# The last down products by tile of tokens: outputs transposed from the accumulators and stored in four pieces by two queues

## The chip, the cores and the metric

The kernel runs on one core of one Trainium2 chip. The time of a run is the device time in microseconds; a kernel's time is the median of its runs. The profiled execution is one such run with the hardware profiler on.

## What is computed

```python
def _attn_ref(q, k, v, tau):            # q, k, v: 2 x 6080 x 256, fp32
    qn = q / (np.linalg.norm(q, axis=1, keepdims=True) + 1e-06)
    kn = k / (np.linalg.norm(k, axis=1, keepdims=True) + 1e-06)
    s = kn.transpose(0, 2, 1) @ qn / tau
    a = softmax(s)                      # over the last axis
    return v @ a
def _moe_ref(x, w_in, w_out):           # 12160 tokens, 256 -> 2048 -> 256
    r = np.maximum(x @ w_in, 0.0)
    return (r * r) @ w_out
# out = _moe_ref(_moe_ref(attn, w_in1, w_out1), w_in2, w_out2)
```

The softmax is written in one line here. The attention matrix is only 256 x 256 for each of the two batches, and the kernel folds it into the first layer's `w_in`. Nearly all of the work is the two layers of up product, squared ReLU and down product.

## The kernel before

All matrices of channels lie with channels on the 128 partitions and tokens along the free dimension. Each layer is cut into 12 units (`LAYER`), 24 in all (`UNITS`). A unit is two tiles of tokens, t = 0 and t = 1, of 512 tokens each, and of 480 each in the last unit of a batch (`width`), so the very last unit has tiles of 480. A unit is worked in 8 periods (`QUADS`), each for one slice of the 2048 hidden channels, 192 periods in all (`PERIODS`). In a period the up product of a 2 x 2 block of (hidden half, tile of tokens) is made in seven products `p1` to `p7` in the manner of Strassen, each of three matmuls of split operands (high x high, high x low, low x high). ACT and DVE turn them into the four blocks of g = relu(h)^2, split into `gh` and `gl`: G11 and G21 belong to the tile t = 0 (the two hidden halves), G12 and G22 to the tile t = 1.

The down products `d11`, `d21` (tile 0) and `d22`, `d12` (tile 1) multiply these by the two halves `d` of the 256 output channels and add into four PSUM banks, which are `y_ps[d, t]` = bank 3 + 2t + d. They belong to the period before the one whose up products run: in the PE's program of period k the products `p` of k and the down products of k - 1 are interleaved. At k = 192 (`PERIODS`) there are no up products left, and only the 24 matmuls of `d11`, `d22`, `d21` and `d12` of period 191 remain, in this order.

Each engine's program is written out by hand in its own block, in order, and the engines meet at semaphores. At the end of a unit ACT copies the accumulators from PSUM to the SBUF tile `xf` (`take_y`: for t = 0 after `d21`, for t = 1 after `d12`, two copies each). In the second layer DVE then transposes each 32 x 32 block of these copies within `xf` (`make_out`, L829, two transposes for each t), and SP stores the result (`store_out`, L281). The store of one t is 8 DMAs: one for each group `a` of 32 partitions and each `d`, whose contiguous runs are 32 channels of one token, or 128 bytes. For the last unit this stands behind the loop over the periods in each engine's program:

```python
            take_y(UNITS - 1, 1)          # ACT; t = 0 was taken in period 192
            ...
            make_out(UNITS - 1, 0)        # DVE
            make_out(UNITS - 1, 1)
            ...
            store_out(UNITS - 1, 0)       # SP
            store_out(UNITS - 1, 1)
            sp.wait_ge(out_stored, 256 * LAYER)
```

The last line is the wait for all stores; the program ends with it. DVE makes the low parts `gl` of the last period (L760, `g_low`) in the order G22, G21, G12, behind `add12` (L774) and its `square` (L787); ACT makes the high parts (`high`, L546). ACT issues no DMA in this kernel.

Of the kernel before, what the change touches and what calls it, by code (L numbers as in the profile page):

```python
# [5 lines left out]
def attention_and_two_mlps(nc, q, k, v, tau, w_in1, w_out1, w_in2, w_out2, out):  # L6
# [65 lines left out]
    with ctx:  # L72
# [3 lines left out]
        def sem(name):  # L76
            return ctx.enter_context(nc.semaphore(name))
# [86 lines left out]
        d11_done, d12_done, d22_done, d21_done = sem("d11_done"), sem("d12_done"), sem("d22_done"), sem("d21_done")  # L164
        y0_taken, y1_taken, y_stored = sem("y0_taken"), sem("y1_taken"), sem("y_stored")
        out_ready, out_stored = sem("out_ready"), sem("out_stored")
        chain = sem("chain")


# [32 lines left out]


        SOFT = (PAIRS - 1) * QUADS

        block = ctx.enter_context(nc.Block())

        @block.sync
        def _(sp):
# [66 lines left out]
            def store_out(u, t):  # L276
                sp.wait_ge(out_ready, 2 * (u - LAYER) + t + 1)
                n = width(u)
                for a, d, dst in blocked(outs, u, t):
                    src = xf[a * SQ32:(a + 1) * SQ32, 4 + 2 * t + d, 0:n].rearrange("p (n c) -> p n c", c=SQ32)  # L280
                    sp.dma_start(dst, src).then_inc(out_stored, 16)  # L281
# [16 lines left out]
            for step in range(PERIODS + 1):  # L298
# [26 lines left out]
                j = o_chunk(step + 2)  # L325
                if j is not None and j >= QUADS:
                    load_o(j)
            store_out(UNITS - 1, 0)
            store_out(UNITS - 1, 1)
            sp.wait_ge(out_stored, 256 * LAYER)  # L330

        @block.gpsimd
# [11 lines left out]
        def _(pe):  # L344
# [71 lines left out]
            def d21(Q):  # L416
                c = Q % QUADS
                pe.wait_ge(g21_lo, Q + 1)
                down(Q, G21, 1, 0, 0, False, c == QUADS - 1)
                down(Q, G21, 1, 0, 1, False, c == QUADS - 1).then_inc(d21_done, 1)  # L420

            def d12(Q, d):
                c = Q % QUADS
                if d == 0:
                    pe.wait_ge(g12_lo, Q + 1)
                mm = down(Q, G12, 0, 1, d, False, c == QUADS - 1)
                if d == 1:
                    mm.then_inc(d12_done, 1)

            def raw_logits(m, hi, lo):  # L430
# [82 lines left out]
                mm.then_inc(qk_used, 1)  # L513
            transpose_probs(0)
            fold(0)
            for k in range(PERIODS + 1):
                up, dn = k < PERIODS, k > 0
                if up:
                    p1(k)
                    p2(k)  # L520
                if dn:
                    d11(k - 1)
                beside(k)
                if up:
                    p6(k)
                    p5(k)
                if dn:
                    d22(k - 1)
                if up:
                    p7(k)  # L530
                if dn:
                    d21(k - 1)
                    d12(k - 1, 0)
                if up:
                    p4(k)
                if dn:
                    d12(k - 1, 1)
                if raw_half(k) is not None:
                    raw_logits(raw_half(k), *raw_parts(k))
                if up:  # L540
                    p3(k)

        @block.scalar
        def _(act):
# [174 lines left out]
            for k in range(PERIODS + 1):  # L719
                up, dn = k < PERIODS, k > 0  # L720
                u, p = divmod(k, QUADS)
                if dn:
                    square21(k - 1)
                if up:
                    copy_p1(k)
                if dn:
                    high(k - 1, G21, F21, c21_sq, d21_done, g21_hi)
                if p == 1 and u > 0:
                    take_y(u - 1, 1)
                if dn:  # L730
                    high(k - 1, G12, F12, c12_sq, d12_done, g12_hi)
                beside_early(k)
                if up:
                    copy_u(k)
                    high(k, G11, F11, c11_sq, d11_done, g11_hi)
                beside_mid(k)
                if up:
                    copy_v(k)
                if p == 0 and u > 0:
                    take_y(u - 1, 0)  # L740
                beside_late(k)
                if up:
                    relu21(k)
                    high(k, G22, F22, c22_sq, d22_done, g22_hi)
            take_y(UNITS - 1, 1)

        @block.vector
        def _(dve):
# [228 lines left out]
            for k in range(PERIODS + 1):  # L977
                up, dn = k < PERIODS, k > 0
                if dn:
                    add12(k - 1)  # L980
                    square(k - 1, F12, c12_added, c12_sq)
                    g_low(k - 1, G22, F22, g22_hi, g22_lo)
                if up:
                    add11(k)
                    square(k, F11, c11_added, c11_sq)
                if dn:
                    g_low(k - 1, G21, F21, g21_hi, g21_lo)
                    g_low(k - 1, G12, F12, g12_hi, g12_lo)
                beside_early(k)
                if up:  # L990
                    g_low(k, G11, F11, g11_hi, g11_lo)
                beside_mid(k)
                if up:
                    add22(k)
                    square(k, F22, c22_added, c22_sq)
                beside_late(k)
            make_out(UNITS - 1, 0)
            make_out(UNITS - 1, 1)


# [22 lines left out]
```

## Time and profile before

| | us |
|---|---|
| median of 3 runs | 2101.57 (2101.32 to 2105.85) |
| profiled execution, its own time | 2102.23 |
| its span, first to last instruction | 2100.4 |
| PE busy | 2066.2 (98% of the span) |
| DVE busy | 1613.1 (77%) |
| ACT busy | 1202.4 (57%) |
| start of the last matmul | 2088.94 |
| issue of the last unit's 16 stores | 2090.39, for 8.21 |

The span is the time between the first and the last instruction of the profiled execution, and lies inside its own time. A timeline row gives the start on the core's clock from the start of the span, and the duration. A DMA row's duration is the time that the issuing queue (SPq) took for the instruction; "to landing" counts from the issue to the arrival of the last byte. Matmul rows overlap, since they are pipelined: the distance of two starts is what one costs.

### The profile page before, as it was taken

The page shows a single profiled execution, that of the slowest core. Times are in us where ns is not written, and L with a number is a line of the kernel's source. Part 1 is how long each engine was busy: PE and PEld are TensorE (multiplying, and loading weights), DVE is VectorE, ACT ScalarE, POOL GpSimd, SP SyncE. Part 2 cuts the span into 40 slices and gives each one's busy share as a digit, 9 for nine tenths or more (in the row PEclk, how much of TensorE's full clock was granted, in tenths as well). Part 3 has the DMA queues.
Part 4 walks back from the last instruction along what each step waited for, and adds up shares of the span by engine and source line. Part 5 has one row for each costly group of instructions (what it writes and reads, how often), then busy time and mean ns, then how long its engine had stood idle before and what let it go on. Part 6 is the DMA issues. An engine that isn't in the chain of part 4 may idle for free.

```text
span 2100.4 us, 26208 instructions
## 1 busy us (share of the span) xinstructions
PE 2066.2 (98%) x9292; PEld 1723.8 (82%) x9292; DVE 1613.1 (77%) x2453; ACT 1202.4 (57%) x2071; POOL 2.7 (0%) x9
## 2 busy tenths in 40 slices
PE   8799999999999999999999999999999999999997
PEld 7688888888888888888888788888888888888886
DVE  6798888878778787777778877777777777777775
ACT  4566666666566555555556655555555555555553
POOL 0000000000000000000000000000000000000000
PEclk9899999999999999999999999999999999999999
DMA  8302022130201101011102011011011010110111
GB/s 273 85 11 71 31 81 60 41 90 23 62 25 41 31 11 41 20 20 30 47 5 89 21 41 41 1 41 39 1 41 37 4 41 24 17 41 1 40 20 20
DMA packets 233939, 86.90 MB, mean 41 GB/s; under 512 B 203440, under 2 KB 221872, under 8 KB 231248
## 3 DMA queue, kind: packets, MB, share of 16 engines
q1 hardware_dynamic: 233808, 85.23, 15.9%
q8 instruction: 73, 1.20, 0.2%
q14 instruction: 58, 0.48, 0.1%
HBM read 60.29 MB, written 24.90 MB: 41 GB/s over the span
## 4 chain that ended last, share of the span: by engine, by line
PE 94%; DVE 4%; ACT 1%; issue 1%; DMA 1%; SPq 0%; DVEq 0%; ACTq 0%
PE bank L360 16%; PE bank L359 16%; PE bank L361 16%; PE bank L350 14%; PE bank L351 14%; PE bank L352 14%; PE bank L510 2%; PE bank L476 1%; DVE gl L760 1%; DVE g_sb L787 1%; PE bank L442 1%; PE bank L440 1%; PE bank L438 1%; DMA qk<-in_k 0%; DVE wsl L760 0%
## 5 line engine op out<-in xcount | busy, mean ns | idle before, releaser
L359 PE MATMUL bank<-gh,oh 128*128 128x512 f32 (+1 forms) x1536 | 595.1, 387 | 1.3 <-DVE gl L760 0.7
L360 PE MATMUL bank<-gl,oh 128*128 128x512 f32 (+1 forms) x1536 | 594.9, 387 | 0.0
L361 PE MATMUL bank<-gh,ol 128*128 128x512 f32 (+1 forms) x1536 | 594.9, 387 | 0.0
L350 PE MATMUL bank<-xh,wsh 128*128 128x512 f32 (+1 forms) x1344 | 526.1, 391 | 11.5 <-DVE xl L760 7.2
L351 PE MATMUL bank<-xl,wsh 128*128 128x512 f32 (+1 forms) x1344 | 521.4, 388 | 0.0
L352 PE MATMUL bank<-xh,wsl 128*128 128x512 f32 (+1 forms) x1344 | 521.2, 388 | 0.0
L760 DVE TENSOR_TENSOR gl<-g_sb,gh 128x512 fp32r<-128x512 f32 (+1 forms) x768 | 491.9, 679 | 2.6 <-ACT gh L546 2.6
L546 ACT ACTIVATE gh<-g_sb 128x512 fp32r<-128x512 f32 (+1 forms) x768 | 460.2, 621 | 6.9 <-DVE g_sb L787 6.8
L546 ACT ACTIVATE p_sb<-bank 128x512 f32<-128x512 f32 (+1 forms) x384 | 227.8, 593 | 344.1 <-PE bank L352 343.9
L787 DVE SCALAR_TENSOR_TENSOR g_sb<-g_sb 128x512 f32<-128x512 f32 (+1 forms) x576 | 395.5, 687 | 19.7
L359 PEld LDWEIGHTS bank<-gh,oh 128*128 128x128 f32 x1536 | 288.3, 188 | 60.5 <-issue 1.9
L360 PEld LDWEIGHTS bank<-gl,oh 128*128 128x128 f32 x1536 | 288.3, 188 | 57.4
L361 PEld LDWEIGHTS bank<-gh,ol 128*128 128x128 f32 x1536 | 288.3, 188 | 57.2
L774 DVE TENSOR_TENSOR g_sb<-bank,u_sb 128x512 f32<-128x512 f32 (+1 forms) x192 | 131.6, 685 | 252.2 <-PE bank L352 237.2
L350 PEld LDWEIGHTS bank<-xh,wsh 128*128 128x128 f32 x1344 | 252.6, 188 | 67.2 <-issue 9.8
L352 PEld LDWEIGHTS bank<-xh,wsl 128*128 128x128 f32 x1344 | 252.5, 188 | 50.6
L351 PEld LDWEIGHTS bank<-xl,wsh 128*128 128x128 f32 x1344 | 252.7, 188 | 48.6
L570 ACT ACTIVATE g_sb<-bank 128x512 f32<-128x512 f32 (+1 forms) x192 | 114.0, 594 | 267.5 <-PE bank L352 267.5
L781 DVE TENSOR_TENSOR g_sb<-bank,p_sb 128x512 f32<-128x512 f32 (+1 forms) x192 | 131.4, 684 | 127.9 <-ACT p_sb L546 120.5
L546 ACT ACTIVATE u_sb<-bank 128x512 f32<-128x512 f32 (+1 forms) x192 | 114.1, 594 | 169.1 <-PE bank L352 167.1
L767 DVE TENSOR_TENSOR g_sb<-bank,p_sb 128x512 f32<-128x512 f32 (+1 forms) x192 | 131.8, 686 | 28.6 <-PE bank L352 3.3
L575 ACT ACTIVATE g_sb<-g_sb 128x512 f32<-128x512 f32 (+1 forms) x192 | 118.8, 619 | 0.0
(84 smaller groups left out, 955.5 us busy)
## 6 DMA issues: line engine op xcount, KB each, us to landing
v_sb<-in_v SPq DMA_DIRECT2D x160, 64.0 KB, 2.4
y_mid<-xf SPq DMA_DIRECT2D x10, 1024.0 KB, 4.8
xf<-y_mid SPq DMA_DIRECT2D x10, 1024.0 KB, 5.4
out<-xf SPq DMA_DIRECT2D x160, 64.0 KB, 2.2
raw<-in_q SPq DMA_DIRECT2D x22, 256.0 KB, 2.8
raw<-in_k SPq DMA_DIRECT2D x22, 256.0 KB, 3.4
qk<-in_q SPq DMA_DIRECT2D x10, 512.0 KB, 4.6
qk<-in_k SPq DMA_DIRECT2D x10, 512.0 KB, 5.6
```

The costliest lines, as they stand in the source:

```text
L350: nc.tensor.matmul(ps[:, 0:n], wsh[:, c, cols], ah, start=first, stop=False, skip_group_check=not first)
L351: nc.tensor.matmul(ps[:, 0:n], wsh[:, c, cols], al, start=False, stop=False, skip_group_check=not first)
L352: return nc.tensor.matmul(ps[:, 0:n], wsl[:, c, cols], ah, start=False, stop=True, skip_group_check=not first)
L359: nc.tensor.matmul(ps, oh[:, half, c, cols], gh[:, g, 0:n], start=first, stop=False)
L360: nc.tensor.matmul(ps, oh[:, half, c, cols], gl[:, g, 0:n], start=False, stop=False)
L361: return nc.tensor.matmul(ps, ol[:, half, c, cols], gh[:, g, 0:n], start=False, stop=last)
L546: return nc.scalar.activation(dst, src, ACT.Copy)
L760: return nc.vector.tensor_tensor(dst, x, as32(hi), ALU.subtract)
L767: nc.vector.tensor_tensor(g_sb[:, F11, 0:n], ps_b[:, 0:n], p_sb[:, 0:n], ALU.add).then_inc(c11_added, 1)
L774: nc.vector.tensor_tensor(g_sb[:, F12, 0:n], ps_c[:, 0:n], u_sb[:, 0:n], ALU.add).then_inc(c12_added, 1)
L781: nc.vector.tensor_tensor(g_sb[:, F22, 0:n], ps_c[:, 0:n], p_sb[:, 0:n], ALU.add).then_inc(c22_added, 1)
L787: nc.vector.scalar_tensor_tensor(out=h, in0=h, scalar=0.0, in1=h, op0=ALU.max, op1=ALU.mult)\
```

## The change

The change touches only what belongs to the last period and to the outputs of the last unit. PE's down products are taken out of the loop at k = 192 and written in the order `d11`, `d21`, `d22`, `d12`, so that tile 0 is complete before tile 1 is begun. Each of the four accumulators has its own step of a new semaphore `y_last`. DVE makes G21's low part ahead of the square of G12. ACT's four copies are gone: DVE transposes the four accumulators straight from PSUM into `xf`, one piece for each (d, t), each with its own step of a new semaphore `last_ready`. A piece is stored by 4 DMAs, two issued by SP and two by ACT.

```diff
+        def last_pieces(n):
+            t, d = divmod(n, 2)
+            w = width(UNITS - 1)
+            return [(dst, xf[a * SQ32:(a + 1) * SQ32, 4 + n, 0:w].rearrange("p (n c) -> p n c", c=SQ32))
+                    for a, dd, dst in blocked(outs, UNITS - 1, t) if dd == d]
...
-            store_out(UNITS - 1, 0)
-            store_out(UNITS - 1, 1)
+            for n in range(4):
+                sp.wait_ge(last_ready, n + 1)
+                for dst, src in last_pieces(n)[0:2]:
+                    sp.dma_start(dst, src).then_inc(out_stored, 16)
             sp.wait_ge(out_stored, 256 * LAYER)
...
-                down(Q, G21, 1, 0, 0, False, c == QUADS - 1)
-                down(Q, G21, 1, 0, 1, False, c == QUADS - 1).then_inc(d21_done, 1)
+                for d in range(2):
+                    mm = down(Q, G21, 1, 0, d, False, c == QUADS - 1)
+                    if Q == PERIODS - 1:
+                        mm.then_inc(y_last, 1)
+                if Q < PERIODS - 1:
+                    mm.then_inc(d21_done, 1)
...
-                if d == 1:
+                if Q == PERIODS - 1:
+                    mm.then_inc(y_last, 1)
+                elif d == 1:
                     mm.then_inc(d12_done, 1)
...
+            d11(PERIODS - 1)
+            d21(PERIODS - 1)
+            d22(PERIODS - 1)
+            d12(PERIODS - 1, 0)
+            d12(PERIODS - 1, 1)
...
-                if p == 0 and u > 0:
+                if p == 0 and 0 < u < UNITS:
                     take_y(u - 1, 0)
...
-            take_y(UNITS - 1, 1)
+            for n in range(4):
+                act.wait_ge(last_ready, n + 1)
+                for dst, src in last_pieces(n)[2:4]:
+                    act.dma_start(dst, src).then_inc(out_stored, 16)
...
                     add12(k - 1)
+                    if not up:
+                        g_low(k - 1, G21, F21, g21_hi, g21_lo)
                     square(k - 1, F12, c12_added, c12_sq)
...
-            make_out(UNITS - 1, 0)
-            make_out(UNITS - 1, 1)
+            for n in range(4):
+
+                dve.wait_ge(y_last, n + 1)
+                wait(dve, out_stored, 256 * (LAYER - 1))
+                w = width(UNITS - 1)
+                nc.vector.transpose(xf[:, 4 + n, 0:w], y_ps[n % 2, n // 2][:, 0:w]).then_inc(last_ready, 1)
```

On PE, the rows behind the last `d11` (banks 3 and 4 are tile 0, banks 5 and 6 tile 1), before:

```order
L359 MATMUL bank5<-gh,oh 128x480 [waits g22_lo]
L360 MATMUL bank5<-gl,oh 128x480
L361 MATMUL bank5<-gh,ol 128x480
...
L359 MATMUL bank3<-gh,oh 128x480 [waits g21_lo]
L360 MATMUL bank3<-gl,oh 128x480
L361 MATMUL bank3<-gh,ol 128x480
L359 MATMUL bank4<-gh,oh 128x480
...
L359 MATMUL bank5<-gh,oh 128x480 [waits g12_lo]
```

and of the change, where the same lines have the numbers L369 to L371:

```order
L369 MATMUL bank3<-gh,oh 128x480 [waits g21_lo]
L370 MATMUL bank3<-gl,oh 128x480
L371 MATMUL bank3<-gh,ol 128x480
L369 MATMUL bank4<-gh,oh 128x480
...
L369 MATMUL bank5<-gh,oh 128x480 [waits g22_lo]
L370 MATMUL bank5<-gl,oh 128x480
L371 MATMUL bank5<-gh,ol 128x480
...
L369 MATMUL bank5<-gh,oh 128x480 [waits g12_lo]
```

The six matmuls of `d21` have moved ahead of the six of `d22`.

On DVE, its last rows (L774 is `add12`, L787 the square, L760 `g_low`, L829 the transposes), before:

```order
L774 TENSOR_TENSOR g_sb<-bank2,u_sb 128x480 [waits g12_lo,u_copied,p3_done]
L787 SCALAR_TENSOR_TENSOR g_sb<-g_sb 128x480 [waits c12_added]
L760 TENSOR_TENSOR gl<-g_sb,gh 128x480 [waits g22_hi]
L760 TENSOR_TENSOR gl<-g_sb,gh 128x480 [waits g21_hi]
L760 TENSOR_TENSOR gl<-g_sb,gh 128x480 [waits g12_hi]
L829 STREAM_TRANSPOSE xf<-xf 128x480 [waits out_stored,y0_taken]
L829 STREAM_TRANSPOSE xf<-xf 128x480
L829 STREAM_TRANSPOSE xf<-xf 128x480 [waits out_stored,y1_taken]
L829 STREAM_TRANSPOSE xf<-xf 128x480
```

and of the change (L794, L807, L780 and L1025 are the same operations):

```order
L794 TENSOR_TENSOR g_sb<-bank2,u_sb 128x480 [waits g12_lo,u_copied,p3_done]
L780 TENSOR_TENSOR gl<-g_sb,gh 128x480 [waits g21_hi]
L807 SCALAR_TENSOR_TENSOR g_sb<-g_sb 128x480 [waits c12_added]
L780 TENSOR_TENSOR gl<-g_sb,gh 128x480 [waits g22_hi]
L780 TENSOR_TENSOR gl<-g_sb,gh 128x480 [waits g12_hi]
L1025 STREAM_TRANSPOSE xf<-bank3 128x480 [waits out_stored,y_last]
L1025 STREAM_TRANSPOSE xf<-bank4 128x480 [waits out_stored,y_last]
L1025 STREAM_TRANSPOSE xf<-bank5 128x480 [waits out_stored,y_last]
L1025 STREAM_TRANSPOSE xf<-bank6 128x480 [waits out_stored,y_last]
```

One low part has moved up past the square, and the transposes read the PSUM banks and wait for PE alone.

On ACT, the rows behind its last `high`, before:

```order
L546 ACTIVATE xf<-bank3 128x480 [waits x_lo,d21_done]
L546 ACTIVATE xf<-bank4 128x480
L546 ACTIVATE xf<-bank5 128x480 [waits d12_done]
L546 ACTIVATE xf<-bank6 128x480
```

and of the change:

```order
L765 DMA out<-xf 32x15x32 [waits last_ready]
L765 DMA out<-xf 32x15x32
L765 DMA out<-xf 32x15x32 [waits last_ready]
L765 DMA out<-xf 32x15x32
L765 DMA out<-xf 32x15x32 [waits last_ready]
L765 DMA out<-xf 32x15x32
L765 DMA out<-xf 32x15x32 [waits last_ready]
L765 DMA out<-xf 32x15x32
```

The copies are gone, and half of the 16 stores stand in their place; SP keeps the other eight, in four pairs that wait for `last_ready` in the same way.

## Rows read from the trace of the kernel before

**Rows 1.** the page: busy time of the engines, and the chain that ended last

```profile
PE 2066.2 (98%) x9292; PEld 1723.8 (82%) x9292; DVE 1613.1 (77%) x2453; ACT 1202.4 (57%) x2071; POOL 2.7 (0%) x9
...
PE 94%; DVE 4%; ACT 1%; issue 1%; DMA 1%; SPq 0%; DVEq 0%; ACTq 0%
```

**Rows 2.** timeline of SP's queue, end: start us, us, engine, line, operation

```profile
2090.39 8.21 SPq L281 DMA_DIRECT2D out<-xf  x16
```

**Rows 3.** the line of the stores, last unit (duration min/median/max)

```profile
L281 SPq DMA_DIRECT2D out<-xf x16: 316/483/486, 2090.4 to 2098.1; - x16
...
DMA to landing us min/median/max: 1.7/1.9/1.9
```

**Rows 4.** what SP's queue waited for at the end (us, times, longest)

```profile
SPq L72 <- DMA out<-xf: 1.4, 1, 1.4
```

**Rows 5.** timeline of PE: start us, us (idle before, releaser)

```profile
2084.04 0.38 PE L361 MATMUL bank<-gh,ol 128*128 128x480 f32 x1
2085.14 0.48 PE L359 MATMUL bank<-gh,oh 128*128 128x480 f32 x1 [0.71 <-DVE gl L760]
...
2087.64 0.38 PE L361 MATMUL bank<-gh,ol 128*128 128x480 f32 x1
...
2088.94 0.38 PE L361 MATMUL bank<-gh,ol 128*128 128x480 f32 x1
```

**Rows 6.** timeline of DVE at the same place

```profile
2083.16 0.66 DVE L774 TENSOR_TENSOR g_sb<-bank,u_sb 128x480 f32<-128x480 f32 x1 [1.89 <-PE bank L352]
2083.86 0.66 DVE L787 SCALAR_TENSOR_TENSOR g_sb<-g_sb 128x480 f32<-128x480 f32 x1
2084.43 1.79 DVE L760 TENSOR_TENSOR gl<-g_sb,gh 128x480 fp32r<-128x480 f32 x3
```

**Rows 7.** timeline of ACT at the same place

```profile
2083.45 0.61 ACT L546 ACTIVATE gh<-g_sb 128x480 fp32r<-128x480 f32 x1
2084.55 0.60 ACT L546 ACTIVATE gh<-g_sb 128x480 fp32r<-128x480 f32 x1 [0.49 <-DVE g_sb L787]
2088.05 1.03 ACT L546 ACTIVATE xf<-bank 128x480 f32<-128x480 f32 x2 [2.90 <-PE bank L361]
2089.35 1.03 ACT L546 ACTIVATE xf<-bank 128x480 f32<-128x480 f32 x2 [0.27 <-PE bank L361]
```

**Rows 8.** groups of DVE by shape, last 25 us

```profile
L760 DVE TENSOR_TENSOR gl<-g_sb,gh 128x480 fp32r<-128x480 f32 x7 | 4.2, 652 | 0.0
L829 DVE STREAM_TRANSPOSE xf<-xf 128x480 f32<-128x480 f32 x4 | 2.5, 657 | 3.0 <-ACT xf L546 2.9
L787 DVE SCALAR_TENSOR_TENSOR g_sb<-g_sb 128x480 f32<-128x480 f32 x3 | 2.0, 658 | 0.1
L767 DVE TENSOR_TENSOR g_sb<-bank,p_sb 128x480 f32<-128x480 f32 x1 | 0.7, 658 | 0.1
```

**Rows 9.** windows at the end: length, engines' busy us, PEclk, DMA share, GB/s

```profile
2090.40:2091.20 0.80, 0.00 (x0) 0.00 (x0) 0.78 (x2) 0.00 (x0) 0.00 (x0) 1.00 0.00 0
2091.20:2099.52 8.32, 0.00 (x0) 0.00 (x0) 0.46 (x1) 0.00 (x0) 0.00 (x0) 0.70 0.70 118
2099.52:2100.40 0.88, 0.00 (x0) 0.00 (x0) 0.00 (x0) 0.00 (x0) 0.00 (x0) 0.50 0.01 1
```

**Rows 10.** DMA packets of the last 12.4 us

```profile
DMA packets 7936, 0.98 MB, mean 79 GB/s; under 512 B 7936, under 2 KB 7936, under 8 KB 7936
```

**Rows 11.** window in an earlier unit's stores, issued behind the xf load

```profile
1948.25:1948.50 0.25, 0.25 (x3) 0.21 (x2) 0.25 (x2) 0.00 (x0) 0.00 (x0) 1.00 1.38 213
```

**Rows 12.** DMA packets of that stretch

```profile
DMA packets 2557, 0.32 MB, mean 182 GB/s; under 512 B 2557, under 2 KB 2557, under 8 KB 2557
```

**Rows 13.** SP's queue at one load of q and k, with idle time ahead

```profile
10.72 0.33 SPq L218 DMA_DIRECT2D qk<-in_q  x1
11.09 0.43 SPq L218 DMA_DIRECT2D qk<-in_k  x1
```

**Rows 14.** the stores of that earlier unit

```profile
L281 SPq DMA_DIRECT2D out<-xf x16: 487/508/1969, 1943.6 to 1953.6; - x16
```

More of the change, by code:

```diff
@@ L166, in attention_and_two_mlps @@
         out_ready, out_stored = sem("out_ready"), sem("out_stored")
+        y_last, last_ready = sem("y_last"), sem("last_ready")
         chain = sem("chain")
@@ L515, in _ @@
             fold(0)
[L516 to L520, printed above, removed]
+            for k in range(PERIODS):
+                dn = k > 0
+                p1(k)
+                p2(k)
                 if dn:
@@ L523, in _ @@
                 beside(k)
-                if up:
-                    p6(k)
-                    p5(k)
+                p6(k)
+                p5(k)
                 if dn:
                     d22(k - 1)
-                if up:
-                    p7(k)
+                p7(k)
                 if dn:
@@ L533, in _ @@
                     d12(k - 1, 0)
-                if up:
-                    p4(k)
+                p4(k)
                 if dn:
@@ L539, in _ @@
                     raw_logits(raw_half(k), *raw_parts(k))
-                if up:
-                    p3(k)
+                p3(k)
+            d11(PERIODS - 1)
[3 more added lines that the diff above has]
+            d12(PERIODS - 1, 1)
         @block.scalar
@@ L985, in _ @@
                     square(k, F11, c11_added, c11_sq)
+                if dn and up:
+                    g_low(k - 1, G21, F21, g21_hi, g21_lo)
                 if dn:
-                    g_low(k - 1, G21, F21, g21_hi, g21_lo)
                     g_low(k - 1, G12, F12, g12_hi, g12_lo)
```

## The prediction

> **What bounds the kernel now.** I read the page first: PE is busy for 98% of the span, and the chain that ended last is 94% PE, 4% DVE and 0% DMA [rows 1]. Through the loop nothing but PE counts, and the change touches nothing in the loop. So the question is the tail alone. The timeline of SP's queue shows it: from 2090.39 us SP issues 16 stores in 8.21 us, 0.513 us each, and nothing else is left [rows 2]. Of a store's 0.513 us, 0.483 are the instruction; only the first one, issued after an idle time, took 0.316 [rows 3]. The last starts at 2098.1, lands 1.9 us later [rows 3], for which SP waits 1.4 us after its last issue [rows 4], to 2100.0; the span ends 0.4 us behind that. PE's last matmul starts at 2088.94 and ends at 2089.32 [rows 5]. So the tail behind PE is 11.1 us, of which 8.2 are SP's issuing. The 16 DMA engines are not full there: from 2091.20, 0.8 us after the first issue, to 2099.52 their share is 0.70 at 118 GB/s, and 0.88 us lie behind the last packet [rows 9]; all of it is 7936 small packets, 0.98 MB [rows 10].
>
> **The change, part by part.**
>
> *The order of the down products.* Before, PE stands idle between d11 (last start 2084.04) and d22 (2085.14), for DVE's low part of G22, which started at 2084.43 [rows 5, 6]: 0.71 us from the start of a low part to the matmul. Now the first low part is G21's. `add12` ends at 2083.82 [rows 6], G21's high part at 2083.45 + 0.61 = 2084.06 [rows 7]; the low part starts at 2084.10 and d21 at 2084.81, 0.33 us sooner than a matmul started before. Behind it: the square to 2085.3, G22's low part to 2085.9, ACT's high part of G12 (0.60 [rows 7]) to 2085.96, G12's low part to 2086.65 (each DVE step 0.65 [rows 8]). From 2085.14 to 2088.94 PE starts 17 matmuls behind the first, 0.22 us apart [rows 5]. It wants G22 at 2084.81 + 6 x 0.22 = 2086.2 and G12 at 2087.5, so neither makes it wait; the delay of the square and of G22 by one low part is hidden by d21, and without that cover it would cost up to 0.65. PE's last matmul comes 0.33 earlier: start 2088.61, end 2088.99. d12 for d = 0 ends three matmuls, 0.65, before that, at 2088.34.
>
> *The copies and the transposes.* Before, tile 0 was complete when PE ended the matmul of 2087.64 at 2088.02 [rows 5]; two copies of ACT (1.03 [rows 7]) and two transposes (0.66 each [rows 8]) later SP began. Now the copies are gone. Tile 0 is complete at 2084.81 + 1.3 + 0.2 = 2086.3, before DVE is free at 2086.65, so DVE sets the start: pieces 0 and 1 are ready at 2087.30 and 2087.95. Piece 2 waits for PE: 2088.37 to 2089.02, piece 3 to 2089.67. Here the cost of a transpose that reads PSUM is not shown by this trace. From below, it is the 657 ns of one that reads SBUF; L767, which reads a bank, takes as long as L787, which does not (658 and 658 [rows 8]). From above I allow double, 1.31, since a second reading would be no more than the whole operation again. I take 0.65, by the nearest row. With 1.31 the pieces are ready at 2087.96, 2089.27, 2090.6 and 2091.9.
>
> *The stores on SP.* The first store starts at 2087.30 instead of 2090.39: **3.1 us**. With eight of 0.513 (the first 0.35), in pairs as the pieces come: 2087.30, 2087.65; 2088.17, 2088.68; 2089.20, 2089.71; 2090.22, 2090.74. From its second pair on SP never waits for a piece. With 1.9 to land and 0.4 the span would end at 2093.0, if ACT and the DMA engines kept up. ACT has nothing else to do from 2085.96 on, and nothing is queued behind its waits for `last_ready` but its own stores.
>
> *The DMA engines.* Twice the rate of issue asks for 2 x 118 = 236 GB/s, and that is not there. In the earlier unit whose stores were issued behind the 1 MB load of `xf`, the engines had a backlog, and packets under 512 B went at 213 GB/s with a share of 1.38 (packets overlap) [rows 11, 12]. For 0.98 MB that is 4.6 us. From above: the last unit's packets had the engines 0.70 busy for 8.32 us [rows 9], 5.8 us if they can't overlap across two queues. Packets would begin 0.8 us after the first issue, at 2088.1, end at 2092.7 (or 2093.9), and the span 0.88 us later: 2093.6 (or 2094.8). I take the first, since that row is of the same stores with a backlog, which two queues will make here.
>
> *The sum.* 2100.4 - 2093.6 = **6.8 us** less, 0.32%: 3.1 from the earlier start, 3.7 from the pace. Against the profiled execution's 2102.23 that gives 2095.4; the median of the runs shown stands 0.66 below that execution, so 2101.57 - 6.8 = **2094.8**. ACT's issue is the open cost: the trace has none. From below, SP's 0.316 of a first store; from above, the 1.97 of a store whose queue was backed up [rows 14]. I take SP's 0.483, the same instruction. Up to 0.57 us each it is hidden by the DMA engines' work (2087.30 + 7 x 0.57 + 2.3 = 2093.6); at 0.70 the end is 2094.5.
>
> **The rivals.**
>
> *A: as above.* With its bounds (DMA work 4.6 to 5.8 us, transposes 0.65 to 1.31, ACT's issue up to 0.7, no bound but SP's issue at 2093.0) the gain is 7.4 to 5.0 (2087.96 + 0.8 + 5.8 + 0.88 = 2095.4), and the time **2094.2 to 2096.6**. Chance 0.58.
>
> *B: the two queues take turns.* A store costs SP 0.483 us when it follows another, and 0.316 after an idle time [rows 3]; the loads of q and k show 0.33 and then 0.43 [rows 13]. So some of it is a wait on what the one before has engaged. If this is one piece of hardware for both queues, a second queue adds no pace. 16 x 0.513 from 2087.30 put the last start at 2095.0, the end at 2097.3: a gain of 3.1, time **2098.5**. Against it: the difference may lie in SP's own queue, and the trace can't tell the two apart. Chance 0.28, with half-way forms between 2096.6 and 2098.5 counted in it. The Trainium skill has such a rule: DMA: Bandwidth & Descriptors (Queues, rings and completion order) says that SP and ACT each own a row of rings but no descriptor generator of their own, and Perfetto Trace Analysis (Per-instruction lifecycle) that the generator is locked by the issuing sequencer, within the profiled time. By that rule 2098.5; the first and the later stores' durations agree with a lock, without showing whose it is.
>
> *C: ACT issues slowly.* Then the span ends at 2087.30 + 7x + 2.3, x for one issue. At x = 1.0 it is 2096.6, gain 3.8, time **2097.8**; chance 0.10.
>
> *D: slower than before.* The same place with x above 1.54 us, where the gain is gone; at the longest issue seen, 1.97, the span ends at 2103.4 and the time is **2104.6**; slower by over 0.2% from x = 2.15. That a backlog stalls an issue is seen [rows 14], but it held up one of 16. Chance 0.04.
>
> **How the numbers follow.** 0.2% is 4.2 us, about what a measurement of this kernel tells from no change (the three runs shown differ by 4.5). Faster by more needs under 2097.4: all of A and a few hundredths from the quicker forms of B and C, 0.61. Within 0.2%: the rest of B and C, and most of D, 0.36. Slower: 0.03. The range, 2093.8 to 2099.2, holds A with half a microsecond below its best end, and B at 2098.5 with 0.7 of scatter.
>
> **What would show it.** Right: ACTq rows at 0.5 us beside SPq rows in the same microseconds, a DMA share above 1 and over 180 GB/s from 2088.3 to 2092.7, the first store at 2087.3, PE's last matmul at 2088.6, transposes at 0.65, the end at 2093.6. Wrong: SPq and ACTq rows of 0.8 to 1.0 us each while both are issuing, with a DMA share at 0.7 (B); ACTq rows alone long (C, D); transposes over 0.7, or a first store behind 2087.6, where the step on DVE fails; or a loop whose time has moved, for which I see no cause.

## The result, and the profile after

The changed kernel took 2097.07 us (median of 8 runs, 2096.05 to 2101.09), the kernel before beside it 2102.64 us (8 runs, 2101.32 to 2105.85). The ratio is 0.9973, with a 95% interval of 0.9964 to 0.9982: faster, by 5.6 us.

The profiled execution of the change was one of its longer ones (2101.09 us, span 2099.3), so its span must not be held against the 2100.4 of before. The difference lies at the start, where the two programs are the same. SP's third pair of loads of q and k is issued here at 12.22 us, and at 10.72 before [rows 13]:

```profile
12.22 0.33 SPq L226 DMA_DIRECT2D qk<-in_q  x1
```

and two stretches of the same matmuls on the critical chain, the last products of k and q and one step of the fold of the attention matrix into `w_in`, ran here at a granted clock (the third number from the right) of 0.61 and 0.54, and before at 1.00 and 0.99. That is most of the time at the lower of the two levels (1.2 GHz) against 2.4 GHz. They took 1.69 and 1.53 us longer for it. First before, then the change (PE's busy time and number of matmuls stand first behind the length):

```profile
47.49:50.18 2.69, 2.69 (x13) 2.38 (x14) 1.80 (x10) 1.69 (x3) 0.95 (x1) 1.00 0.79 136
70.48:72.37 1.89, 1.89 (x10) 1.64 (x10) 1.38 (x2) 0.00 (x1) 0.00 (x0) 0.99 0.45 70
```

```profile
48.91:53.29 4.38, 4.38 (x13) 3.53 (x14) 1.79 (x10) 1.69 (x3) 0.95 (x1) 0.61 0.79 131
73.30:76.72 3.42, 3.42 (x10) 2.69 (x10) 1.38 (x2) 0.00 (x0) 0.00 (x0) 0.54 0.00 0
```

With the 1.50 of the loads that makes 4.7, of which some 0.3 is lost again in between. From 15 to 45 us PE had been busy without a break at 1.00 in both executions. Why the clock then fell in this one stays open. From 150 us on the two executions run 4.3 to 4.5 us apart, to the end of the loop. So I measure the tail from a mark at the end of the loop, the start of the last up-product matmul: 2082.74 before, 2087.17 here. The timeline of PE, first the mark in the kernel before, then the change:

```profile
2082.74 0.38 PE L352 MATMUL bank<-xh,wsl 128*128 128x480 f32 x1
```

```profile
2087.17 0.38 PE L362 MATMUL bank<-xh,wsl 128*128 128x480 f32 x1
...
2089.23 0.48 PE L369 MATMUL bank<-gh,oh 128*128 128x480 f32 x1 [0.37 <-DVE gl L780]
...
2093.02 0.38 PE L371 MATMUL bank<-gh,ol 128*128 128x480 f32 x1
```

of DVE (L780 is `g_low`, L807 the square, L1025 the transposes out of the banks):

```profile
2088.51 0.66 DVE L780 TENSOR_TENSOR gl<-g_sb,gh 128x480 fp32r<-128x480 f32 x1 [0.27 <-ACT gh L563]
2089.09 0.65 DVE L807 SCALAR_TENSOR_TENSOR g_sb<-g_sb 128x480 f32<-128x480 f32 x1
2089.66 1.41 DVE L780 TENSOR_TENSOR gl<-g_sb,gh 128x480 fp32r<-128x480 f32 x2
2090.99 1.24 DVE L1025 STREAM_TRANSPOSE xf<-bank 128x480 f32<-128x480 f32 x2
2092.78 1.33 DVE L1025 STREAM_TRANSPOSE xf<-bank 128x480 f32<-128x480 f32 x2 [0.56 <-PE bank L371]
```

the two queues, SP and ACT, from the timeline of all engines:

```profile
2091.69 4.18 SPq L339 DMA_DIRECT2D out<-xf  x8
2091.69 4.35 ACTq L765 DMA_DIRECT2D out<-xf  x8
```

their lines (duration min/median/max, and from issue to landing), first SP's:

```profile
L339 SPq DMA_DIRECT2D out<-xf x8: 316/510/519, 2091.7 to 2095.3; - x8
...
DMA to landing us min/median/max: 1.9/2.7/3.2
```

and ACT's:

```profile
L765 ACTq DMA_DIRECT2D out<-xf x8: 387/534/554, 2091.7 to 2095.5; - x8
...
DMA to landing us min/median/max: 2.2/3.0/3.4
```

what SP waited for behind its last issue, and the line of the transposes:

```profile
SPq L72 <- DMA out<-xf: 3.0, 1, 3.0
```

```profile
L1025 DVE STREAM_TRANSPOSE xf<-bank x4: 640/678/682, 2091.0 to 2093.4; 128x480 f32<-128x480 f32 x4
```

and four windows of the stores (the last three numbers: granted clock, DMA share, GB/s):

```profile
2093.60:2094.00 0.40, 0.00 (x0) 0.00 (x0) 0.40 (x1) 0.00 (x0) 0.00 (x0) 1.00 1.33 205
2094.80:2095.20 0.40, 0.00 (x0) 0.00 (x0) 0.00 (x0) 0.00 (x0) 0.00 (x0) 1.00 1.36 207
2095.60:2096.00 0.40, 0.00 (x0) 0.00 (x0) 0.00 (x0) 0.00 (x0) 0.00 (x0) 1.00 1.51 174
2096.80:2097.20 0.40, 0.00 (x0) 0.00 (x0) 0.00 (x0) 0.00 (x0) 0.00 (x0) 0.91 1.51 173
```

I split the tail in two: the **head**, from the mark to the first store, and the **issue tail**, from the first store to the end of the span.

| us | before | change | forecast for the change |
|---|---|---|---|
| mark to first matmul behind PE's pause | 2.40 | 2.06 | 2.07 |
| mark to start of the last matmul | 6.20 | 5.85 | 5.87 |
| head | 7.65 | 4.52 | 4.56 |
| issue tail | 10.01 | 7.61 | 6.3 |
| mark to end | 17.66 | 12.13 | 10.9 |

The profile gives the span to 0.1 us, so an issue tail and the last row are known to some 0.05, the heads to 0.01. The tail is 5.53 us shorter, 3.13 in the head and 2.40 in the issue tail, and the medians differ by 5.57. Both queues issue 8 stores in the same 4.2 to 4.4 us, where SP alone took 8.21 for 16 [rows 2]. The DMA share is above 1, and the rate, 205 GB/s at first, falls to 173.

### The profile page after: what moved, and what is told of

It is laid out like the page before. It is cut to its first block, busy times and chain, and to the rows that moved or that the text cites. A ratio compares the mean times of both kernels' runs of the same rounds, so it can differ in the third digit from the quotient of the medians.

```text
span 2099.3 us, 26205 instructions
## 1 busy us (share of the span) xinstructions
PE 2069.6 (99%) x9292; PEld 1726.2 (82%) x9292; DVE 1612.4 (77%) x2453; ACT 1200.4 (57%) x2067; POOL 2.7 (0%) x9
## 4 chain that ended last, share of the span: by engine, by line
PE 94%; DVE 4%; ACT 1%; issue 1%; DMA 1%; SPq 0%; DVEq 0%; ACTq 0%
PE bank L369 16%; PE bank L370 16%; PE bank L371 16%; PE bank L360 14%; PE bank L361 14%; PE bank L362 14%; PE bank L526 2%; PE bank L492 1%; DVE gl L780 1%; DVE g_sb L807 1%; PE bank L458 1%; PE bank L456 1%; PE bank L454 1%; DMA qk<-in_k 0%; DVE wsl L780 0%
## 5 line engine op out<-in xcount | busy, mean ns | idle before, releaser
L369 PE MATMUL bank<-gh,oh 128*128 128x512 f32 (+1 forms) x1536 | 595.3, 388 | 0.9 <-DVE gl L780 0.4
L371 PE MATMUL bank<-gh,ol 128*128 128x512 f32 (+1 forms) x1536 | 595.0, 387 | 0.0
L780 DVE TENSOR_TENSOR gl<-g_sb,gh 128x512 fp32r<-128x512 f32 (+1 forms) x768 | 491.7, 678 | 3.0 <-ACT gh L563 2.9
L807 DVE SCALAR_TENSOR_TENSOR g_sb<-g_sb 128x512 f32<-128x512 f32 (+1 forms) x576 | 395.3, 686 | 19.6
L369 PEld LDWEIGHTS bank<-gh,oh 128*128 128x128 f32 x1536 | 288.2, 188 | 59.9 <-issue 1.9
L371 PEld LDWEIGHTS bank<-gh,ol 128*128 128x128 f32 x1536 | 288.2, 188 | 57.5
L794 DVE TENSOR_TENSOR g_sb<-bank,u_sb 128x512 f32<-128x512 f32 (+1 forms) x192 | 131.5, 685 | 252.0 <-PE bank L362 237.5
L787 DVE TENSOR_TENSOR g_sb<-bank,p_sb 128x512 f32<-128x512 f32 (+1 forms) x192 | 131.8, 686 | 28.6 <-PE bank L362 3.3
```

The costliest lines, as they stand in the source:

```text
L369: nc.tensor.matmul(ps, oh[:, half, c, cols], gh[:, g, 0:n], start=first, stop=False)
L371: return nc.tensor.matmul(ps, ol[:, half, c, cols], gh[:, g, 0:n], start=False, stop=last)
L780: return nc.vector.tensor_tensor(dst, x, as32(hi), ALU.subtract)
L787: nc.vector.tensor_tensor(g_sb[:, F11, 0:n], ps_b[:, 0:n], p_sb[:, 0:n], ALU.add).then_inc(c11_added, 1)
L794: nc.vector.tensor_tensor(g_sb[:, F12, 0:n], ps_c[:, 0:n], u_sb[:, 0:n], ALU.add).then_inc(c12_added, 1)
L807: nc.vector.scalar_tensor_tensor(out=h, in0=h, scalar=0.0, in1=h, op0=ALU.max, op1=ALU.mult)\
```

## The experiments

All heads and issue tails are read as above, each from the profiled execution of its run. The heads agree to a few hundredths of a microsecond between executions (the head of the change came out at 4.52 or 4.53 in the six kernels that leave it alone, that of before at 7.63 to 7.65 in three), while whole runs of one kernel spread over 4 us. Only four of the experiments have a time from several runs (one queue, two queues only, old order, transpose first); the others ran once, and their times are not used.

| kernel | head | issue tail | mark to end |
|---|---|---|---|
| before | 7.65 | 10.01 | 17.66 |
| change | 4.52 | 7.61 | 12.13 |
| one queue | 4.52 | 10.02 | 14.54 |
| two queues only | 7.64 | 7.62 | 15.26 |
| old order | 5.36 | 7.61 | 12.97 |
| half of the bytes | 4.52 | 5.68 | 10.20 |
| groups crossed | 4.52 | 7.66 | 12.18 |
| long runs | 4.53 | 5.64 | 10.17 |
| two queues only, by halves | 7.63 | 7.74 | 15.37 |
| with copies | 4.52 | 7.59 | 12.11 |
| by tile | 5.08 | 7.62 | 12.70 |
| stores twice | 4.52 | 13.69 | 18.21 |
| transpose first | 3.76 | 7.61 | 11.37 |

**One queue.** The change, with all its last stores issued by SP.

```diff
-                for dst, src in last_pieces(n)[0:2]:
+                for dst, src in last_pieces(n):
...
-            for n in range(4):
-                act.wait_ge(last_ready, n + 1)
-                for dst, src in last_pieces(n)[2:4]:
-                    act.dma_start(dst, src).then_inc(out_stored, 16)
```

> The changed kernel with all 16 last stores issued by SP. I count two stretches of the profiled execution: the head, from the start of the last up-product matmul to the first store (7.65 us before, 4.52 in the change), and the issue tail, from the first store to the end of the span (10.01 before, 7.61 in the change). Theory 1 (head and pace are separate gains, the second queue gives the pace): head 4.5, issue tail 10.0, together 14.5; time 2.4 us above the change, about 2099.5. Rival (smaller pieces would do, the second queue gives nothing): together 12.1, time as the change, 2097.1.

Head and issue tail came out as the first theory has it. SP's queue in the timeline, the same 8.21 us as before:

```profile
2091.78 8.21 SPq L339 DMA_DIRECT2D out<-xf  x16
```

The time did not: the median of 10 runs is 2101.7 us, ratio 0.9993 (0.9984 to 1.0003) to before. Its runs fall into two groups, five from 2099.49 to 2100.70 and five from 2102.71 to 2103.90; the first is where I expected it. The profiled execution is of the second group, and its start is that of the profiled execution of the change: the third pair of loads at 12.21 us, and 4.38 us for the same matmuls of k and q, which took 2.70 in the profiled executions of before and of all the other experiments. So a median of ten runs can be off by some 2 us here. That this lies at the start is shown for the two long executions that have a trace; for the other runs it is inferred. What the tails show is finer than what the times show, and I rest the rest on the tails.

**Two queues only.** The kernel before, its stores split between the queues (`last_stores(t)` lists the 8 stores of a tile).

```diff
-            store_out(UNITS - 1, 0)
-            store_out(UNITS - 1, 1)
+            for t in range(2):
+                sp.wait_ge(out_ready, 2 * LAYER - 1 + t)
+                for dst, src in last_stores(t)[0:4]:
+                    sp.dma_start(dst, src).then_inc(out_stored, 16)
...
             take_y(UNITS - 1, 1)
+            for t in range(2):
+                act.wait_ge(out_ready, 2 * LAYER - 1 + t)
+                for dst, src in last_stores(t)[4:8]:
+                    act.dma_start(dst, src).then_inc(out_stored, 16)
```

> The kernel before, with its order, copies and out_ready waits, but each tile's 8 stores split between SP and ACT (4 each). Theory 1: head as before, 7.65; the stores are bound by the DMA engines' work on 0.98 MB of 128-byte packets, so the issue tail is 7.4 to 7.6, together 15.2, a gain of 2.5 us: time 2100.1. Rival (turn-taking queues; the gain of the change came from pieces): issue tail 10.0, together 17.7, time as before, 2102.6.

The second queue is worth 2.4 us by itself (time 2100.46 us, 10 runs; ratio 0.9990, 0.9980 to 0.9999). Head and pace are separate gains: the 3.1 of one queue and these 2.4 make the 5.5 of the change, within the rounding of the spans. The DMA view of the last 9.4 us in 40 slices shows the same two paces as in the change, first around 200 GB/s, then 172:

```profile
GB/s 0 0 0 0 0 0 0 0 0 0 0 105 155 195 193 185 209 201 195 213 200 210 210 189 178 171 173 173 173 174 171 172 173 141 29 0 0 0 0 0
DMA packets 7936, 0.98 MB, mean 105 GB/s; under 512 B 7936, under 2 KB 7936, under 8 KB 7936
```

**Old order.** The change, with d22 ahead of d21 on PE and DVE's low parts in the old order.

```diff
-            d21(PERIODS - 1)
             d22(PERIODS - 1)
+            d21(PERIODS - 1)
...
-                    if not up:
-                        g_low(k - 1, G21, F21, g21_hi, g21_lo)
...
-                if dn and up:
-                    g_low(k - 1, G21, F21, g21_hi, g21_lo)
                 if dn:
+                    g_low(k - 1, G21, F21, g21_hi, g21_lo)
                     g_low(k - 1, G12, F12, g12_hi, g12_lo)
```

> The changed kernel with the old order of the last down products (d22 before d21) and of DVE's low parts. Theory 1 (what counts is when the first piece is ready, and all behind it is DMA work): PE completes tile 0 0.33 + 0.78 later than in the change, the first transpose then waits for PE rather than for DVE's low parts, head 5.3, issue tail 7.6 as in the change, together 12.9, time 0.8 above the change. Rival (only PE's end counts): together 12.13 + 0.33 = 12.5. Second rival (order worth nothing): 12.1.

The order is worth 0.84 us and not the 0.33 by which PE ends sooner (time 2098.41 us, 10 runs; ratio 0.9982, 0.9973 to 0.9991). In DVE's timeline the first transpose now waits for PE, 1.17 us:

```profile
2083.92 1.79 DVE L780 TENSOR_TENSOR gl<-g_sb,gh 128x480 fp32r<-128x480 f32 x3
2086.88 2.63 DVE L1023 STREAM_TRANSPOSE xf<-bank 128x480 f32<-128x480 f32 x4 [1.17 <-PE bank L371]
```

**Half of the bytes.** The change, each store cut to 8 of its 15 blocks of 32 tokens; the rest of the last unit's output is left out.

```diff
-            return [(dst, xf[a * SQ32:(a + 1) * SQ32, 4 + n, 0:w].rearrange("p (n c) -> p n c", c=SQ32))
+            return [(dst[:, 0:8, :], xf[a * SQ32:(a + 1) * SQ32, 4 + n, 0:8 * SQ32].rearrange("p (n c) -> p n c", c=SQ32))
```

> The changed kernel with the same 16 stores, each of 8 instead of 15 blocks of 32 tokens; the rest of the last unit's tokens is left out of the output. Theory 1 (the DMA engines' work on small packets sets the end): with 0.53 of the work the engines keep up with the pieces, so the end is set by the last pair of stores: issue tail 3.5 + 1.9 + 0.4 = 5.8 instead of 7.61. Rival (the issue or the landing is the bound): 7.4 to 7.6. On the issue itself: if it is slowed in the change (0.510 on SP and 0.534 on ACT against 0.483) by a shared descriptor generator, it stays so or falls with the descriptors' number; if by the rings' backlog, it falls to 0.483 on SP.

**Long runs.** The change, the same bytes as one contiguous run of 1920 bytes for each partition; the last unit's output lies in another order.

```diff
-            return [(dst, xf[a * SQ32:(a + 1) * SQ32, 4 + n, 0:w].rearrange("p (n c) -> p n c", c=SQ32))
+            base = (UNITS - 1) % PAIRS * 2 * TILE + n * (w // 2)
+            flat = outs[(UNITS - 1) % LAYER // PAIRS, base:base + w // 2, :].rearrange("n c -> (n c)").rearrange("(p x) -> p x", p=P)
+            return [(flat[a * SQ32:(a + 1) * SQ32, :], xf[a * SQ32:(a + 1) * SQ32, 4 + n, 0:w])
```

> The changed kernel with the same 16 stores of the same bytes, but each partition's 480 values written as one contiguous run of 1920 bytes, so the last unit's outputs lie in another order than the reference's. Theory 1 (the engines' work on 7936 small packets is the bound behind the first store): the work falls by more than half and the end is set by the last pair of stores, issue tail 5.7 to 5.9. Rival (the bytes are the bound, as into the HBM): 7.6.

Both end at 5.7 us behind the first store, which is the start of the last store (3.3 to 3.4), its landing (1.9 to 2.0) and the 0.4 to the end of the span. So the bound of the change is neither the issue nor the landing nor the bytes, but the engines' work on its 7936 small packets; with long runs the same 0.98 MB went in a tenth of the packets (768 in the stretch of the view):

```profile
DMA packets 768, 0.98 MB, mean 189 GB/s; under 512 B 256, under 2 KB 768, under 8 KB 768
```

The issue itself, with half of the bytes on SP and on ACT, and with long runs on SP:

```profile
L339 SPq DMA_DIRECT2D out<-xf x8: 316/452/454, 2088.4 to 2091.8; - x8
...
DMA to landing us min/median/max: 1.5/1.7/1.7
```

```profile
L765 ACTq DMA_DIRECT2D out<-xf x8: 386/463/473, 2088.4 to 2091.8; - x8
```

```profile
L341 SPq DMA_DIRECT2D out<-xf x8: 337/425/437, 2087.6 to 2090.8; - x8
```

Beside ACT's stores, a store of 48 packets takes SP 0.425 us, one of 272 takes 0.452 and one of 496 takes 0.510; alone, one of 496 takes 0.483 [rows 3]. Most of an issue is fixed, about 0.42. The fall to 0.452 is below both of the values that I had set against each other, since fewer packets shorten an issue by themselves, so it decides nothing on why 0.483 became 0.510.

**Groups crossed**, and **two queues only, by halves.** In the first, the change, SP stores the groups a = 0 and 2 and ACT 1 and 3. In the second, which starts from the kernel with two queues only, SP stores d = 0 and ACT d = 1.

```diff
-                for dst, src in last_pieces(n)[0:2]:
+                for dst, src in last_pieces(n)[0:4:2]:
...
-                for dst, src in last_pieces(n)[2:4]:
+                for dst, src in last_pieces(n)[1:4:2]:
```

```diff
-                for dst, src in last_stores(t)[0:4]:
+                for dst, src in last_stores(t)[0::2]:
...
-                for dst, src in last_stores(t)[4:8]:
+                for dst, src in last_stores(t)[1::2]:
```

> The changed kernel with SP storing the partition groups a = 0 and 2 of each piece and ACT a = 1 and 3 (before: 0 and 1, 2 and 3). In the change the stores run at 206 GB/s while the backlog grows and at 172 from 2095.6 us on, with a DMA share of 1.51. Theory P (the fall comes from both queues having a backlog, so that each engine has packets of two rings in flight): nothing changes, head 4.5, issue tail 7.6. Theory Q (the fall comes from where the two queues write or read at the same time): another pace, issue tail off by more than 0.2.

> The kernel before with two queues (as in e2_two_queues_only), but SP stores the channels' half d = 0 and ACT d = 1, where e2 gave SP the partition groups 0 and 1 and ACT 2 and 3. Theory P (a backlog in both rings slows the engines): as e2, head 7.65, issue tail 7.62, with 172 GB/s at the end. Theory Q (place): another issue tail by more than 0.2, since the queues now write different runs of 512 bytes and read the same partitions.

The issue tails are 7.66 and 7.74 against 7.61 and 7.62, so where the queues write moves the end by about 0.1 us at most, under the 0.2 that I had set. It is not without effect on the course: by halves, the pace swings between 150 and 211 GB/s and is 174 to 184 toward the end, where the other split has two plain levels and ends at 172. I had expected 172 there.

**With copies.** The change, with ACT's copies back, each piece copied to `xf` and transposed there.

```diff
-            for n in range(4):
-                act.wait_ge(last_ready, n + 1)
-                for dst, src in last_pieces(n)[2:4]:
-                    act.dma_start(dst, src).then_inc(out_stored, 16)
+            copy_piece(0)          # waits y_last, copies y_ps to xf, increments y_copied
+            copy_piece(1)
+            store_piece(0)         # waits last_ready, two stores
+            copy_piece(2)
+            copy_piece(3)
+            store_piece(1)
+            store_piece(2)
+            store_piece(3)
...
-                dve.wait_ge(y_last, n + 1)
+                dve.wait_ge(y_copied, n + 1)
...
-                nc.vector.transpose(xf[:, 4 + n, 0:w], y_ps[n % 2, n // 2][:, 0:w]).then_inc(last_ready, 1)
+                nc.vector.transpose(xf[:, 4 + n, 0:w], xf[:, y_place[n % 2, n // 2], 0:w]).then_inc(last_ready, 1)
```

> The changed kernel with ACT's four copies put back: each accumulator is copied to xf and transposed there, ACT issuing its stores between the copies. By my steps the copies 0 and 1 end (2086.5 and 2087.1 on the clock of the kernel before) before DVE is free for the transposes, so the head stays 4.5, and those of tile 1 cost 0.58 each behind PE, which the DMA backlog hides: together 12.1 to 12.5, the more for ACT's stores that come behind its copies. Rival (the copies are worth what they were before, 1.03 us): head 5.5, together 13.2.

The copies cost nothing, 12.11 against 12.13. ACT's timeline shows the first two done at 2086.13, and DVE's that the second pair of transposes comes 1.17 us behind the end of the first:

```profile
2085.01 1.12 ACT L563 ACTIVATE xf<-bank 128x480 f32<-128x480 f32 x2
2086.41 0.92 ACTq L772 DMA_DIRECT2D out<-xf  x2
2087.50 1.22 ACT L563 ACTIVATE xf<-bank 128x480 f32<-128x480 f32 x2 [1.38 <-PE bank L371]
2088.16 3.11 ACTq L772 DMA_DIRECT2D out<-xf  x6
```

```profile
2085.71 1.23 DVE L1041 STREAM_TRANSPOSE xf<-xf 128x480 f32<-128x480 f32 x2
2088.10 1.33 DVE L1041 STREAM_TRANSPOSE xf<-xf 128x480 f32<-128x480 f32 x2 [1.17 <-ACT xf L563]
```

The first two copies cover themselves with DVE's low parts. The last two pieces come later than in the change, and the stores of the first two cover that only in part, as the windows of the stores show:

```profile
2088.90:2089.40 0.50, 0.00 (x0) 0.00 (x0) 0.50 (x1) 0.00 (x0) 0.00 (x0) 1.00 0.89 151
2091.40:2091.90 0.50, 0.00 (x0) 0.00 (x0) 0.00 (x0) 0.00 (x0) 0.00 (x0) 0.50 1.39 209
```

The engines fall below full, to 151 GB/s, for half a microsecond. But with less of a backlog they still run at 209 GB/s 5 us behind the first store, where the change has been down at 172 to 174 for a microsecond, and the tail comes out the same.

**By tile.** The change, both stores of a tile waiting for both of its pieces.

```diff
-                sp.wait_ge(last_ready, n + 1)
+                sp.wait_ge(last_ready, n // 2 * 2 + 2)
...
-                act.wait_ge(last_ready, n + 1)
+                act.wait_ge(last_ready, n // 2 * 2 + 2)
```

> The changed kernel with the stores of a tile waiting for both of its pieces. Theory 1: the first store waits for one more transpose, head 4.52 + 0.6 = 5.1, the issue tail stays at 7.6, together 12.8. Rival (four pieces are worth nothing against two, since the DMA work is the bound in any case): 12.1.

Four pieces instead of two are worth 0.56 us, all in the head.

**Stores twice.** The change, each last store issued once more by the same queue, from the same tile into a scratch tensor `more` of the output's shape.

```diff
-                for dst, src in last_pieces(n)[2:4]:
+                for dst, src in last_pieces(n)[2:4] + more_pieces(n)[2:4]:
...
+                for dst, src in more_pieces(n)[0:2]:
+                    sp.dma_start(dst, src).then_inc(out_stored, 16)
-            sp.wait_ge(out_stored, 256 * LAYER)
+            sp.wait_ge(out_stored, 256 * (LAYER + 1))
```

> The changed kernel with every last store issued a second time, into a scratch tensor in DRAM, by the same queue: 32 stores, 1.97 MB. This tells why the pace falls from 206 to 172 GB/s. Theory P (two rings with a backlog are slower): the fall comes about 4 us behind the first store while both queues go on issuing, the issue tail is 12.5 to 13.2. Theory E (the fall has to do with the end of issuing, which in all runs so far came at the same moment): 206 GB/s until the queues have issued all, issue tail about 11.5.

The first store is at 2087.51; SP issues until 2096.2 and ACT until 2097.0. The issue tail of 13.69 is 0.5 above what I had expected by theory P. The pace falls long before the end of issuing, some 4 us behind the first store, and stays at 172 to the end (last three numbers of a row):

```profile
2090.00:2091.00 1.00, 0.00 (x0) 0.00 (x0) 0.00 (x0) 0.00 (x0) 0.00 (x0) 1.00 1.34 206
2092.00:2093.00 1.00, 0.00 (x0) 0.00 (x0) 0.00 (x0) 0.00 (x0) 0.00 (x0) 0.50 1.51 172
2094.00:2095.00 1.00, 0.00 (x0) 0.00 (x0) 0.00 (x0) 0.00 (x0) 0.00 (x0) 0.50 1.52 173
2098.00:2099.00 1.00, 0.00 (x0) 0.00 (x0) 0.00 (x0) 0.00 (x0) 0.00 (x0) 0.50 1.52 172
```

So the fall has nothing to do with the end of issuing. It comes once stores have piled up in both queues, which fits theory P. That two queues are the reason, and not the depth of the pile itself, was not tested. The 213 GB/s of a single backed-up queue [rows 11] can't tell: that backlog of small packets lasted about 1 us, and two queues, too, ran at 202 to 210 for some 1.5 us before the fall, with a share of 1.3 to 1.4 as well.

**Transpose first.** The change, with piece 0 transposed ahead of DVE's low part of G12.

```diff
+                if not up:
+                    last_transpose(0)      # waits y_last, transposes bank 3, increments last_ready
                 if dn:
                     g_low(k - 1, G12, F12, g12_hi, g12_lo)
...
-            for n in range(4):
+            for n in range(1, 4):
+                last_transpose(n)
```

> The changed kernel with DVE's transpose of piece 0 put ahead of its low part of G12. Piece 0 is complete on PE at 2085.8 on the clock of the kernel before (2084.81 + 0.65 + 0.35), DVE is free for it at 2085.9, and the low part of G12 then ends at 2087.2, before PE wants it at 2087.5. Theory 1 (DVE's order sets the first store, and all behind it is DMA work): head 3.9 instead of 4.52; the issue tail keeps its 7.6 or grows by the little for which the engines now wait for pieces, together 11.5 to 11.8. Rival (the last piece sets the end): together 12.1. Second rival (G12's low part now holds PE up): PE's last matmul later than 5.85 us behind the last up product.

The whole 0.76 us by which the first store is earlier reaches the end, and PE's last matmul stays at 5.85. Both came out better than I had expected (head 3.9, together 11.5 to 11.8). DVE's timeline, with one transpose (L1001) between the low parts, and SP's queue:

```profile
2086.52 0.65 DVE L780 TENSOR_TENSOR gl<-g_sb,gh 128x480 fp32r<-128x480 f32 x1
2087.09 0.68 DVE L1001 STREAM_TRANSPOSE xf<-bank 128x480 f32<-128x480 f32 x1
2087.69 0.62 DVE L780 TENSOR_TENSOR gl<-g_sb,gh 128x480 fp32r<-128x480 f32 x1
2088.23 0.67 DVE L1001 STREAM_TRANSPOSE xf<-bank 128x480 f32<-128x480 f32 x1
2089.65 1.33 DVE L1001 STREAM_TRANSPOSE xf<-bank 128x480 f32<-128x480 f32 x2 [0.75 <-PE bank L371]
```

```profile
2087.79 4.51 SPq L339 DMA_DIRECT2D out<-xf  x8
```

It has the shortest tail of all that compute the whole output, 6.29 us below the kernel before; its time is 2096.8 us (5 runs, 2095.85 to 2100.32), ratio 0.9965 (0.9951 to 0.9979). The times can't tell it from the change, the tails do.

## Why the prediction was right, step by step

The sign, the case (A) and the place were right; the time came out at 2097.07 where 2094.8 was forecast. Of these 2.3 us, 1.1 are the kernel before itself, whose median over 8 runs is 2102.64 and not the 2101.57 of the three runs that I started from. The other 1.2 are one term of the sum. The gain, 5.6 us, lies within A's 5.0 to 7.4, but the time lies 0.5 above A's own 2094.2 to 2096.6, in the span that I had left to half-way forms of B; that it was A, the rows of the queues and the experiments tell, and not the time.

*The order of the down products.* Right: d21 began 2.06 us behind the mark (2.07 forecast), PE's last matmul 5.85 (5.87), the square and G22's low part were hidden. I priced it at PE's 0.33, though; undone, it costs 0.84, since what counts is when the accumulator of the first piece is complete. That comes 1.63 us later (the 0.33 and six matmuls), of which DVE's low parts hide 0.8.

*The copies and the transposes.* Right in size: the first store is 3.13 us earlier (3.1). A transpose that reads PSUM took 0.678 us against 0.657 from SBUF before, and 0.674 from SBUF with the copies, so the nearest row was the right one. What I did not say is how the 3.13 divide. Undone one at a time in the change, the order costs 0.84, the pieces 0.56 and the reading from PSUM nothing. The rest, 1.7, belongs to no part alone: each hides another, and only with all of them undone is the first store back at 7.65. The part of the change that looks like its core, outputs straight from the accumulators, is worth nothing as long as the other two are there.

*The stores on SP and ACT.* Right: eight in 4.2 us on SP and 4.35 on ACT. ACT's issue took 0.534 us, against the 0.483 that I took and the bounds 0.316 and 1.97.

*The DMA engines.* **Here a size was off.** The mechanism held (half of the bytes, long runs: 5.7 us instead of 7.61), and the last packet was forecast 5.4 us behind the first store and came at about 6.4: 0.98 MB took 5.6 us, 175 GB/s on average, where I took 4.6, at 213. The row of 213 GB/s was of about a microsecond of backlog in one queue; the two queues held 202 to 210 for some 1.5 us, and then fell to 172. The upper bound of 5.8 was the nearer one, but by luck: it stood for packets that don't overlap, and they do (share 1.51), each being longer in flight. The pace brought 2.40 us and not 3.7.

*Rival B, the queues that take turns,* is refuted as I priced it: both lines show 0.51 and 0.53 us for a store in the same microseconds, one store every 0.27 us, and with one queue the issue tail is 2.4 us longer. A half-way form is not what paced the change either, since half of the bytes took the same 16 issues in 0.4 us less and ended 1.9 us sooner. The rule of the Trainium skill by which I weighed it (Perfetto Trace Analysis, Per-instruction lifecycle: the generator is locked by the issuing sequencer) can hold here for at most 0.27 us of a store, since that is how often the two queues together start one; whether for less, no run here shows. SP's first two stores, which started within 0.01 and 0.1 us of ACT's, took 0.316 and 0.486, as alone [rows 3], and from the third on, when packets were moving, 0.509 to 0.519. The same page's DMA Optimizations say that balancing over the engines that can issue may help when the issuing is the bottleneck, and this trace agrees: 8.21 us of issue became 4.35. *Rival C, a slow ACT,* has its answer in 0.534; *D* with it.

## What to carry to other kernels

When a kernel ends in a burst of stores, find out what paces them: if the queue's rows stand back to back and the DMA share is under 1, a second queue shortens the burst, down to the work of the engines on its packets, and no further. From then on the start of the first store counts most, so look for what delays the first piece, and expect a small delay of what is behind it to be free: here copies that held the last two pieces up by 0.6 us cost nothing. Where whole runs spread by more than the gain, measure from a mark in the trace just ahead of the changed stretch: here that gave the start of the stores to hundredths of a microsecond and the end to a tenth, where a median of ten runs was off by two.

## What I had not expected of the hardware

Two issuing queues move 128-byte packets more slowly once stores have piled up in both: 172 GB/s at a share of 1.51, against 206 in the microseconds before and 213 in a shorter backlog of one queue [rows 11]. The mean packet is then longer in flight, by shares and rates 1.51 x 16 x 128 / 172 = 18 ns against 1.34 x 16 x 128 / 206 = 13 ns before the fall, and 1.38 x 16 x 128 / 213 = 13 ns with one queue. What sets this off was not isolated. The first microseconds of a kernel differ between its executions, and by up to 4.4 us between the profiled executions of before and of the change: in the moment at which the third pair of loads goes out (1.5 us), and in whether single stretches of matmuls in the first 80 us run at 1.2 or at 2.4 GHz (3.2 us), before TensorE settles at 2.4.
